# Wider pieces of scores and value products of two query tiles at once in a fused recurrence and attention kernel

## What was changed

Score rows are cut into pieces of 256 columns (128 before) for query tiles 0 to 3, and of up to 384 columns (192 before) for tiles 4 and 5. A value product takes the query tiles 2m and 2m + 1 of one expert pair at once, with 256 columns for every key tile that both see and 128 for the last key tile, which only the second sees. It runs where that of the second tile ran. The transposed weights aT are held for two query tiles, so `work` is laid out anew (14 x 768 columns, before 10 x 768), the outputs of two tiles follow in two successive units, and the mixing's h steps wait for the stores of the batch before from m = 4 on (before from m = 8).

```diff
@@ -157,12 +157,12 @@
 
 def av_steps(b, v):
 
-    return [("av", b, v)] if 0 <= v < UNITS else []
+    return [("av", b, v // 4, v % 2)] if 0 <= v < UNITS and v % 4 >= 2 else []
 
 
 def out_steps(b, v):
 
-    return [("out", b, v // 2)] if 0 <= v < UNITS and v % 2 == 1 else []
+    return [("out", b, (v - 1) // 2 - v % 4 // 3)] if 3 <= v <= UNITS and v % 4 in (3, 0) else []
 
 
 def softmax_steps(what, b, v, *hs):
@@ -186,7 +186,7 @@
 
     score = [("score", b, t)] if t < UNITS else []
     return (score + softmax_steps("top", b, t, 0) + turn_steps(b, t - 1, 0) + softmax_steps("top", b, t, 1)
-            + softmax_steps("exp", b, t, 0, 1) + turn_steps(b, t - 1, 1) + av_steps(b, t - 2) + out_steps(b, t - 4)
+            + softmax_steps("exp", b, t, 0, 1) + turn_steps(b, t - 1, 1) + av_steps(b, t - 2) + out_steps(b, t - 3)
             + softmax_steps("scale", b, t, 0, 1))
 
 
@@ -194,8 +194,8 @@
 
     x0, x1, z, x2, x3, *us = mixing_steps(b + 1)[:HEAD]
     v = UNITS - 1
-    return (turn_steps(b, v, 0) + [x0] + av_steps(b, v - 1) + [x1, z] + turn_steps(b, v, 1) + [x2] + out_steps(b, v - 2)
-            + [x3] + us[:2] + av_steps(b, v) + us[2:4] + out_steps(b, v) + us[4:])
+    return (turn_steps(b, v, 0) + [x0] + av_steps(b, v - 1) + [x1, z] + turn_steps(b, v, 1) + [x2, x3] + us[:2]
+            + av_steps(b, v) + us[2:4] + out_steps(b, v) + us[4:] + out_steps(b, v + 1))
 
 
 def merged_steps():
@@ -333,12 +333,12 @@
         xs, z = sb("xs", [P, NT, DM]), sb("z", [P, DM])
         uf, ur = sb("uf", [P, 2, S]), sb("ur", [P, HW])
         NB = 4
-        work = sb("work", [P, NM * S])
-        h1 = work[:, :].rearrange("p (m t) -> p m t", m=NM)
+        work = sb("work", [P, 14 * S])
+        h1 = work[:, 0:NM * S].rearrange("p (m t) -> p m t", m=NM)
         a = work[:, 0:NB * S].rearrange("p (j t) -> p j t", j=NB)
-        aT = work[:, NB * S:2 * NB * S].rearrange("p (j t) -> p j t", j=NB)
-        oT = work[:, 8 * S:8 * S + 4 * P].rearrange("p (x j t) -> p x j t", x=2, j=2)
-        ob = work[:, 8 * S + 4 * P:8 * S + 4 * P + OB_DEPTH * DM].rearrange("p (s n) -> p s n", s=OB_DEPTH)
+        oT = work[:, NB * S:NB * S + 4 * P].rearrange("p (x j t) -> p x j t", x=2, j=2)
+        ob = work[:, NB * S + 4 * P:NB * S + 4 * P + OB_DEPTH * DM].rearrange("p (s n) -> p s n", s=OB_DEPTH)
+        aT = work[:, 6 * S:14 * S].rearrange("p (x j t) -> p x j t", x=2, j=NB)
         q, k = sb("q", [P, 2, S]), sb("k", [P, 2, S])
         vg = sb("vg", [P, NT, NV + E])
         mx, cmp4 = sb("mx", [P, NT]), sb("cmp4", [P, 2, NT * E * E])
@@ -739,7 +739,7 @@
                         f, j = args
                         freed(nc.scalar.copy(uf[:, f, j * HW:(j + 1) * HW], b_[:, 0:HW]), *step)
                     elif what == "h":
-                        if args[0] >= 8:
+                        if args[0] >= NB:
                             sent(act, n)
                         is_full(act, *step)
                         freed(nc.scalar.activation(h1[:, args[0], HW:S], half_bank(1, *step)[:, 0:HW], ACT.Relu), *step)
@@ -757,10 +757,10 @@
                         is_full(act, *step)
                         v, h, b0 = args
                         w = min(4, v // 2 + 1 - b0) * P
-                        freed(nc.scalar.copy(aT[:, 2 * (v % 2) + h, b0 * P:b0 * P + w], b_[:, 0:w]), *step)
+                        freed(nc.scalar.copy(aT[:, v // 2 % 2, 2 * (v % 2) + h, b0 * P:b0 * P + w], b_[:, 0:w]), *step)
                     elif what == "av":
                         is_full(act, *step)
-                        freed(nc.scalar.copy(oT[:, args[0] // 2 % 2, args[0] % 2, :], b_[:, 0:P]), *step)
+                        freed(nc.scalar.copy(oT[:, :, args[1], :], b_[:, 0:2 * P].rearrange("p (x t) -> p x t", x=2)), *step)
                     elif what == "out":
                         is_full(act, *step)
                         uses_before = n * NT // OB_DEPTH + args[0] // OB_DEPTH
@@ -1436,7 +1436,7 @@
                     w = (s + 1) * P
                     parts = 2 if v >= 8 else 1
                     wide = w // parts
-                    cuts = list(range(0, wide, 192 if v >= 8 else P)) + [wide]
+                    cuts = list(range(0, wide, 3 * P if v >= 8 else 2 * P)) + [wide]
                     for y in range(parts):
                         for lo, hi in zip(cuts, cuts[1:]):
                             for h in range(2):
@@ -1453,25 +1453,27 @@
                     filled(mm, *step)
                 elif what == "av":
                     b_ = turn(*step)
-                    v = args[0]
-                    s, j = v // 2, v % 2
-                    for h in range(2):
-                        for b0 in range(0, s + 1, 4):
-                            is_out(pe, "turn", n, v, h, b0)
-                    if v == 0:
+                    m, j = args
+                    for v in (4 * m + j, 4 * m + 2 + j):
+                        for h in range(2):
+                            for last in turn_steps(n, v, h):
+                                is_out(pe, *last)
+                    if m == 0:
                         for i in range(NT // 2):
                             is_out(pe, "v", n, i)
-                    for i in range(s + 1):
+                    for i in range(2 * m + 2):
+                        x0 = 0 if i <= 2 * m else 1
                         for h in range(2):
-                            col = (2 * j + h) * HD
-                            mm = nc.tensor.matmul(b_[HD * h:HD * h + HD, 0:P], vg[:, i, col:col + HD],
-                                                  aT[:, 2 * j + h, i * P:(i + 1) * P], start=(i == 0), stop=(i == s))
+                            col, tile = (2 * j + h) * HD, aT[:, x0:2, 2 * j + h, i * P:(i + 1) * P]
+                            to = b_[HD * h:HD * h + HD, x0 * P:2 * P].rearrange("p (x t) -> p x t", t=P)
+                            mm = nc.tensor.matmul(to, vg[:, i, col:col + HD], tile, start=(i == 0),
+                                                  stop=(i >= 2 * m), skip_group_check=True)
                     filled(mm, *step)
                 elif what == "out":
                     b_ = turn(*step)
                     s = args[0]
                     for j in range(2):
-                        is_out(pe, "av", n, 2 * s + j)
+                        is_out(pe, "av", n, s // 2, j)
                     if n == 0 and s == 0:
                         pe.wait_ge(rest_in, 16 * 3)
                     for j in range(2):
```

## What the kernel has to compute

```python
for e in range(E):                                   # E = 4 experts, head width 64
    q = x @ wq[e]
    k = x @ wk[e]
    v = x @ wv[e]
    scores = scale * (q @ k.transpose(0, 2, 1))      # 768 x 768 per batch
    causal = np.triu(np.ones((S, S), dtype=bool), 1)
    scores = np.where(causal, -1000000000.0, scores)
    scores = scores - scores.max(-1, keepdims=True)
    a = np.exp(scores)
    a /= a.sum(-1, keepdims=True) + 1e-09
    ye = a @ v @ wo[e]
    for kk in range(K):                              # K = 2 experts per token
        mask = topk[:, :, kk] == e
        out += mask[..., None] * w[:, :, kk:kk + 1] * ye
```

## Where the time went without the edit

| what | value |
|---|---|
| time, median of 3 runs | 1110.66 us (1104.26 to 1115.12) |
| the profiled execution's own time | 1102.97 us |
| its span in the profile | 1101.2 us |
| mean granted TensorE clock | 0.977 |
| TensorE matmul busy | 1005.2 us (91%), 23136 instructions |
| TensorE weight load busy | 729.8 us (66%), overlaps the matmuls |
| VectorE busy | 580.9 us (53%) |
| ScalarE busy | 435.7 us (40%) |
| GpSimd busy | 323.8 us (29%) |

### Its profile

The page is one execution under the profiler, slowest core; times in us unless marked ns, Lnnn a source line. Parts: engine busy times, 40 slices in busy tenths (PEclk is TensorE's granted clock), DMA queues, the critical chain, the costliest instruction groups (busy, mean ns, idle before and its releaser), DMA issues. The chain is left out here.

```text
span 1101.2 us, 51473 instructions
## 1 busy us (share of the span) xinstructions
PE 1005.2 (91%) x23136; PEld 729.8 (66%) x23136; DVE 580.9 (53%) x1288; ACT 435.7 (40%) x1219; POOL 323.8 (29%) x564
## 2 busy tenths in 40 slices
PE   4888877999999998999999898999999898999987
PEld 3666665667666786666766687666666787555566
DVE  6877862444346887234345787333335775210274
ACT  3766753322223565322223555422123554310165
POOL 4555553333333533123332444122322420000000
PEclk9999998999999999999999999899999998999989
DMA  7233332134122322112211231111110111000000
GB/s 241 73 109 94 110 102 80 39 94 126 48 68 61 94 62 73 32 45 65 67 42 50 86 99 54 58 41 48 41 48 24 50 57 41 21 1 1 1 13 25
DMA packets 47994, 68.38 MB, mean 62 GB/s; under 512 B 19744, under 2 KB 34848, under 8 KB 47776
## 3 DMA queue, kind: packets, MB, share of 16 engines
q1 hardware_dynamic: 47776, 65.09, 19.8%
HBM read 57.19 MB, written 7.86 MB: 59 GB/s over the span
## 5 line engine op out<-in xcount | busy, mean ns | idle before, releaser
L571 POOL TENSOR_TENSOR QI<-R,consts 128x256 f32<-128x256 f32 x180 | 135.0, 763 | 329.5 <-DVE R L793 309.5
L793 DVE COPY R<-PB 128x512 f32<-128x512 f32 (+1 forms) x147 | 95.4, 654 | 71.6 <-PE PB L1067 60.5
L666 ACT COPY R<-PB 128x512 f32<-128x512 f32 (+1 forms) x111 | 65.1, 586 | 151.8 <-PE PB L1067 145.2
L1354 PE MATMUL PB<-uf,W 128*128 128x384 f32 x320 | 112.4, 497 | 0.7 <-issue 0.7
L1386 PE MATMUL PB<-work,W 128*128 128x384 f32 x320 | 109.5, 493 | 0.0
L1059 PE MATMUL PB<-R 64*64 64x64 f32 x4032 | 85.0, 224 | 11.5 <-DVE UP L852 5.1
L1059 PEld LDWEIGHTS PB<-R 64*64 64x64 f32 x4032 | 70.7, 136 | 34.9 <-issue 22.2
L1354 PEld LDWEIGHTS PB<-uf,W 128*128 128x128 f32 x320 | 58.0, 189 | 46.3 <-issue 12.2
L1386 PEld LDWEIGHTS PB<-work,W 128*128 128x128 f32 x320 | 58.9, 190 | 37.5
L982 DVE TENSOR_SCALAR work<-PB 128x384 f32<-128x384 f32 x40 | 22.3, 558 | 115.5 <-PE PB L1361 60.2
L760 ACT COPY work<-PB 128x512 f32<-128x512 f32 (+3 forms) x128 | 53.4, 446 | 57.8 <-PE PB L1451 57.6
(11 more groups left out here) (155 smaller groups left out, 2073.1 us busy)
## 6 DMA issues: line engine op xcount, KB each, us to landing
EA<-ea_dram SPq DMA_DIRECT2D x48, 498.0 KB, 3.5
LA<-la_dram SPq DMA_DIRECT2D x48, 384.0 KB, 3.4
VT<-vt_dram SPq DMA_DIRECT2D x48, 80.0 KB, 3.0
x_mid_dram<-XO SPq DMA_DIRECT2D x192, 20.0 KB, 1.9
xs<-x_mid_dram SPq DMA_DIRECT2D x24, 160.0 KB, 3.4
out_dram<-work SPq DMA_DIRECT2D x24, 160.0 KB, 1.8
W<-w_dram SPq DMA_DIRECT2D x7, 320.0 KB, 4.4
W<-w_dram SPq DMA_DIRECT2D x1, 1280.0 KB, 8.4
```

The lines of the kernel that those rows point to most:

```text
L571: nc.gpsimd.tensor_tensor(QI[j][:].rearrange("p (u g t) -> p u g t", u=2, g=2), src.rearrange("p u (g t) -> p u g t", g=2), eye3.unsqueeze ...
L666: freed(nc.scalar.copy(tile[:, 8 * C:8 * C + hi], ps[:, 1, 0:hi]), group, i)
L793: freed(nc.vector.tensor_copy(tile[:, lo:hi], PB[PLACE[group, i][0]][:, 0, lo:hi]), group, i)
L1354: mm = nc.tensor.matmul(b_[:, j, 0:HW], W1[:, f, lo:lo + P], uf[:, f, j * HW:(j + 1) * HW], start=(f == 0 and m % 2 == 0), stop=(f == 1 an ...
```

## Expected

Beside the recurrence TensorE was taken as the bound, in the last batch a chain from scores over VectorE and ScalarE back to scores. Terms of -5, +2 and +2 us made -1 us: 1110 us predicted, between 1102 and 1119.

## Measured

Run time went up by 1.2%.

| | kernel before | after the change |
|---|---|---|
| median | 1109.4 us (1104.26 to 1115.12) | 1119.97 us (1113.52 to 1122.17) |
| ratio to before | | 1.0119, 95% interval 1.0067 to 1.017 |
| the profiled execution's own time | 1102.97 us | 1118.83 us |
| its span | 1101.2 us | 1117.0 us |
| TensorE matmul busy | 1005.2 us, 23136 instructions | 1008.5 us, 22592 instructions |

The change made the kernel 1.2% slower. Measured again on two chips beside the kernel before, the same change gave 1.0145 (1.0113 to 1.0178) and 1.0095 (1.0061 to 1.013). A ratio comes from all the runs of both kernels, so it can differ by 0.1% from the quotient of the two medians.

What follows compares the result with a forecast made beforehand.

Steps and rivals of the forecast that it cites:

- the price of the late place beside the recurrence: Beside the recurrence: value work in lumps opens waits it used to fill; put at 1 to 3 us, 2 us in the sum.
- Narrow instructions already stream nearly back to back: Value and score matmuls on TensorE: weight loads are hidden, so fewer instructions save at most 5 us, about 4 beside the recurrence.
- The end grows by 2.1 us: Last batch, after the last transposes: 22 blocks of 128 columns where there were 12, 2.1 us more at the very end.
- ScalarE's evictions of the value products off the path: ScalarE: evictions of the value products are halved, but off the path; no term in the sum.
- the argument for the end: Last batch: value products wait for the second query tile; they earlier ran while TensorE waited anyway; 2.1 us more.
- Value work in lumps: Beside the recurrence: of four units two have double value work, two none; waits it filled open, 1 to 3 us.
- 8.7 us of idle time in 90 us: Beside the recurrence: TensorE's idle time in the profile before, from which 1 to 3 us for opened waits was estimated.
- The way to the slower side: Three overlapped batches: lumps expose the recurrence's waits, 4 to 5 us each, for 1124 us; slower by over 1% given 0.13.

## Looking back

### Why the prediction was wrong, and what made the kernel slower

The forecast was 1110 us, between 1102 and 1119: a saving of up to 5 us, against 2 us at the end of the kernel and 1 to 3 us beside the recurrence. The kernel took 1119.97 us, 1.2% more than before (interval 0.7% to 1.7%), and 1.45% and 0.95% more when it was measured again on two chips.

Three kinds of stretches are spoken of below. An "overlapped" stretch runs from a batch's first scores to the next batch's first mixing matmul, with the recurrence beside it (batches 0 to 2). A "tail" follows it, in which the batch's last attention steps stand among mixing matmuls. The "end" is what follows the last scores of the last batch.

**The main cause.** The change makes the value product of query tile 4 wait for tile 5, two units later, and this late pair is what costs. With tiles 4 and 5 put back one at a time in their old places, and all else of the change kept, the kernel took 1105.29 us beside 1110.11 us before (ratio 0.9953), and on another chip 1104.8 us beside 1106.96 us (0.9976), where the full change took 1123.93 us. With only tiles 4 and 5 paired it took 0.9% more than before, on two chips.

**Why the late place costs.** In its old place tile 4's product ran in time that TensorE would otherwise have waited, and cost nothing: with four fifths of it left out of the kernel before, 7 us of streaming, the kernel was not faster (1105.55 us against 1102.54 us). In the new place it stands behind the last softmax of the batch. In the tails and at the end TensorE is then the bound, and there the product is paid in full, 3.1 us and 2.1 us. That is not all. With four fifths of the product left out of the full change, the kernel still took 0.76% more than before (1109.24 us against 1102.54 us), with the overlapped stretches as long as ever (293.2 us, 43 us of them idle). So a larger part lies in waits beside the recurrence. In the first traces a wait of 2.6 us ahead of the last transposes of batch 2's overlapped stretch is gone, and the output products wait 3.0 us for ScalarE's evictions where they waited 0.9 us. These outputs moved together with the value products, and no run tells the two apart.

**Form or place.** With the value products late but in 128-column matmuls, the kernel took 1122.03 us (1.0093); the form makes no measurable difference. The wide score pieces alone took 1105.89 us against 1110.11 us, 0.9968 (0.9939 to 0.9998), so they don't cause the loss.

**The step that failed** is the price of the late place beside the recurrence, which the sum had at 2 us. Measured over three traces of the change and two of before, it is 7.6 us in the overlapped stretches and 3.1 us in the tails. Point by point:

- *Narrow instructions already stream nearly back to back, so the saving is at most 5 us.* Right in the main: the busy time of the value products fell from 51.0 to 47.5 us and that of the scores from 57.5 to 55.1 us, 5.9 us in sum. How much of it reached the total isn't shown.
- *The end grows by 2.1 us, the streaming of tile 4's product.* Right in mechanism, too small in size. The end went from 14.5 us to 17.4 us: 2.1 us of streaming, and 0.6 us because the output products now wait for an eviction (both tiles' results arrive at once). The forecast had called ScalarE's evictions of the value products off the path; here one is on it. In one of three traces of the change the end was 18.9 us, since the clock was at its lower level for 3.4 us there and the last transposes took 2.79 us instead of 1.50 us.
- *The tails.* This term was missing: the argument for the end, that late work has no wait left to fill, was made for the last batch alone. Every batch ends in the same way. In batches 0 to 2 half of the moved work falls among the next batch's mixing matmuls, where TensorE has no idle time at all: 12.5, 12.5 and 10.6 us became 13.5, 13.5 and 11.7 us, 3.1 us in sum, in every trace with the late pair and the whole work (3.3 us with its matmuls at 128 columns).
- *Value work in lumps (two units of four have double, two none) costs 1 to 3 us beside the recurrence.* That emptied waits would open was foreseen, the size and the place were missed. The overlapped stretches took 290 us in sum before (two traces) and 297.5 us after (three), 7.6 us more, although 1.1 us of value product had left each of them. Idle time rose by 10 us, from 33 to 44 us. The lumps of tiles 0 to 3 alone cost nothing; it takes the late pair of tiles 4 and 5. The forecast took its 1 to 3 us from 8.7 us of idle time in 90 us, and such a share doesn't tell what a moved piece of work had hidden, nor what will wait in its new place.
- *The clock.* No term for it. In the overlapped stretches TensorE spent 24 and 10 us (before) and 20, 24 and 27 us (after) at the lower level. If TensorE were the bound all through, each us there would cost half a us, so about 3 of the 7.6 us, an estimate from these five traces. Over all runs the clock doesn't make the loss: on the chip of 0.95% its mean was 0.9735 in eight runs of the change and 0.9726 in 25 runs of before, the same. On the chip of 1.45% it was 0.968 and 0.974, which may be why the loss is larger there. With 6.5 us of thrown-away matmuls near the emptied places the three stretches were 2.6, 2.9 and 3.5 us shorter than those of the change on the same chip, with 10 us at the lower level instead of 27 us and 8 us less idle time. Both came back together, so their shares aren't separated.
- *The way to the slower side, lumps that expose the recurrence's waits in all three batches, 4 to 5 us each, for 1124 us.* This was the nearer story: 2.5 us a batch in the overlapped stretches, plus the tails and the end. But the forecast gave being slower by over 1% a chance of 0.13 only.

The sum as measured: 7.6 us in the overlapped stretches, 3.1 us in the tails, 2.9 to 4.4 us at the end, -0.3 us in the rest of the last batch, 13 to 15 us; the three rises of the median were 10.6, 17.0 and 10.1 us. With tiles 4 and 5 apart in batches 0 to 2 only, the kernel was level with before (1.0005); apart in the last batch only, it stayed at 1.0079. So most of the loss lies beside the recurrence and in the tails, and the end is the smaller part.

Open is the share of pairing tiles 0 to 3. Alone it cost nothing; with the late pair of 4 and 5 it added 5 to 9 us of idle time beside the recurrence, but 7 us to the time on one chip and 1 us on another. Nor is any version shown to beat the kernel before: wide scores alone and tiles 4 and 5 apart came out 0.2 to 0.5% lower, and the kernel before came out 0.25% lower than itself (0.9945 to 1.0005).

### What to carry to other kernels

Ask of any work that a change moves what its old place cost. If the engine waited right behind it, it may have been free, and batching it later charges its full length where the engine is full, at every batch's end and not only at the last. Leaving the work out of the old kernel tests that in one run, before the rewrite; leaving it out of the new kernel too shows how much of a loss is the work itself and how much is new waits. Count columns and not instructions for matmuls that already stream back to back. Here it was the last tiles of a batch that must not be batched.

### What the runs showed of the hardware

- Float32 value matmuls with 64 weight columns, written in pairs to the two halves of the output's partitions, cost by columns: 88 instructions of 128 columns took 5.02 us in the last batch's two last steps (57 ns each, the first one's fill included), 48 with the same columns in pieces of up to 256 took 4.97 us. Nearly halving the instruction count was worth 0.05 us.
- More matmuls didn't make the kernel slower: with 40 more instructions in each of three stretches, these took 290.4 us, below all three traces without them (294.7, 298.3 and 299.4 us). On the same chip the granted clock was 0.98 in all three, and 0.92, 0.98 and 0.96 without them. It is one trace.
- The same wait of 2.2 us was followed once by transposes at 1.2 GHz (2.79 us for twelve) and twice by transposes at 2.4 GHz (1.50 us) in one and the same kernel. One trace doesn't settle what a wait does to the clock.
